# Order of the three partial products of a split matrix product: lo x hi first, then hi x lo, then hi x hi

**Trace summary.** The page is one execution under the profiler, slowest core; times in us unless marked ns, Lnnn a source line. Parts: engine busy times, 40 slices in busy tenths (PEclk is TensorE's granted clock), DMA queues, the critical chain, the costliest instruction groups (busy, mean ns, idle before and its releaser), DMA issues.

```text
span 1007.1 us, 12318 instructions
## 1 busy us (share of the span) xinstructions
PE 976.6 (97%) x4172; PEld 783.6 (78%) x4172; DVE 643.2 (64%) x957; ACT 437.2 (43%) x713; POOL 366.4 (36%) x300
## 2 busy tenths in 40 slices
PE   7699899999999999999999999999999999999998
PEld 3357667788888888888888888888888888888886
DVE  4789999974348974438975338975347984443433
ACT  3346666662216662216662125662225652222211
POOL 4659999850005850004860004760004770000000
PEclk9899999999999999999999999999999999999999
DMA  9653121000001000001000001000001000001001
GB/s 270 165 185 115 53 63 42 1 11 1 1 1 63 0 11 0 0 0 61 0 10 0 0 0 61 0 10 0 0 0 41 0 0 1 1 1 41 1 1 41
DMA packets 17848, 31.47 MB, mean 31 GB/s; under 512 B 3760, under 2 KB 13865, under 8 KB 17062
## 3 DMA queue, kind: packets, MB, share of 16 engines
q1 hardware_dynamic: 17816, 31.07, 10.2%
HBM read 21.79 MB, written 9.26 MB: 31 GB/s over the span
## 4 chain that ended last, share of the span: by engine, by line
PE 81%; POOL 1%; DVE 0%; ACT 0%; issue 0%; ACTq 0%
PE PS L415 27%; PE PS L416 27%; PE PS L417 27%; POOL g_lo L874 0%; DVE h L798 0%; POOL x_lo L235 0%; ACT neg L608 0%; DVE stage L768 0%; ACT g_hi L613 0%; ACT wo_hi L221 0%; ACT x_hi L581 0%; ACTq L612 0%; DVE a_sb L782 0%
## 5 line engine op out<-in xcount | busy, mean ns | idle before, releaser
L874 POOL TENSOR_TENSOR g_lo<-h,g_hi 128x502 fp32r<-128x502 f32 x192 | 257.5, 1362 | 430.0 <-ACT g_hi L613 430.0
L415 PE MATMUL PS<-g_lo,wo_hi 128*128 128x502 f32 x768 | 301.4, 393 | 11.1 <-POOL g_lo L874 7.6
L416 PE MATMUL PS<-g_hi,wo_lo 128*128 128x502 f32 x768 | 299.4, 390 | 0.0
L417 PE MATMUL PS<-g_hi,wo_hi 128*128 128x502 f32 x768 | 298.6, 389 | 0.0
L620 ACT ACTIVATE h<-PS 128x502 f32<-128x502 f32 x192 | 113.0, 591 | 354.7 <-PE PS L417 354.6
L806 DVE CAST g_hi<-h 128x502 fp32r<-128x502 f32 x192 | 80.5, 419 | 281.2 <-PE PS L417 278.6
L798 DVE SCALAR_TENSOR_TENSOR h<-neg,sign,h 128x502 f32<-128x502 f32 x192 | 191.3, 1036 | 26.6 <-ACT neg L608 26.6
L415 PEld LDWEIGHTS PS<-g_lo,wo_hi 128*128 128x128 f32 x768 | 144.4, 188 | 50.8 <-POOL g_lo L874 11.9
L417 PEld LDWEIGHTS PS<-g_hi,wo_hi 128*128 128x128 f32 x768 | 144.6, 188 | 30.0
L416 PEld LDWEIGHTS PS<-g_hi,wo_lo 128*128 128x128 f32 x768 | 144.6, 188 | 29.0
L608 ACT ACTIVATE neg<-h,slope 128x502 f32<-128x502 f32 x192 | 126.8, 708 | 68.6 <-DVE h L790 68.6
(11 more groups left out here) (84 smaller groups left out, 740.5 us busy)
## 6 DMA issues: line engine op xcount, KB each, us to landing
out_dram<-stage SPq DMA_DIRECT2D x12, 502.0 KB, 3.3
xin<-xfold_dram SPq DMA_DIRECT2D x4, 1032.0 KB, 14.8
stage<-w_out_dram SPq DMA_DIRECT2D x16, 256.0 KB, 3.1
uv_scratch<-uv_out SPq DMA_DIRECT2D x4, 753.0 KB, 6.1
uv<-uv_scratch SPq DMA_DIRECT2D x6, 502.0 KB, 4.0
w_raw<-w_in_dram SPq DMA_DIRECT2D x8, 256.0 KB, 7.3
stage<-w_in_dram SPq DMA_DIRECT2D x8, 256.0 KB, 2.9
xin<-xfold_dram SPq DMA_DIRECT2D x2, 975.6 KB
```

Source lines behind the costliest of these rows:

```text
L415: nc.tensor.matmul(dst, a_hi, b_lo, start=first, stop=False)
L416: nc.tensor.matmul(dst, a_lo, b_hi, start=False, stop=False)
L417: last = nc.tensor.matmul(dst, a_hi, b_hi, start=False, stop=final)
L874: nc.gpsimd.tensor_tensor(g_lo[:, i, s, :], h[:, i, s, :], g_hi[:, i, s, :].bitcast(F32), ALU.subtract).then_inc(lo1_done, 1)
```

**Starting point.**

| | before |
|---|---|
| median of 3 runs | 1005.72 us (1005.07 to 1006.09) |
| span of the profiled execution | 1007.1 us |
| TensorE matmuls (PE) | 976.6 us busy, 97%, x4172 |
| TensorE weight loads (PEld) | 783.6 us busy, 78%, x4172 |
| VectorE / ScalarE / GpSimd busy | 643.2 / 437.2 / 366.4 us |
| granted TensorE clock | full in 39 of 40 slices, 0.8 in one slice at the start |

**Computes.**

```python
def reference(x, w_in1, w_out1, alpha, w_in2, w_out2):   # cut
    X = np.fft.fft(np.fft.fft(x, axis=1), axis=2).real.astype(np.float32)
    x = X.reshape(6016, 256)
    h = x @ w_in1                                    # 256 -> 2048
    g = np.maximum(h, 0.0) + alpha * np.minimum(h, 0.0)
    x = g @ w_out1                                   # 2048 -> 256
    h = x @ w_in2
    g = h * (1.0 / (1.0 + np.exp(-h)))
    return g @ w_out2
```

**Modification.** The first two matmuls of `three` change places. The group's start flag goes to the new first one. The stationary operand's order goes from hi, lo, hi to lo, hi, hi, and the moving operand's from lo, hi, hi to hi, lo, hi. The last matmul, its flags and its increment stay, as do all waits.

```diff
             def three(dst, a_hi, a_lo, b_hi, b_lo, first=True, final=True, done=None):
 
-                nc.tensor.matmul(dst, a_hi, b_lo, start=first, stop=False)
-                nc.tensor.matmul(dst, a_lo, b_hi, start=False, stop=False)
+                nc.tensor.matmul(dst, a_lo, b_hi, start=first, stop=False)
+                nc.tensor.matmul(dst, a_hi, b_lo, start=False, stop=False)
                 last = nc.tensor.matmul(dst, a_hi, b_hi, start=False, stop=final)
                 if done is not None:
                     last.then_inc(done, 1)
```

**Outcome.** The edit hardly moved the run time (+0.37%).

With the new order the kernel takes 1009.98 us (1009.51 to 1011.19, 5 runs) against 1005.72 us: the ratio is 1.0037, with a 95% interval of 1.0024 to 1.005. The change made it slower by about 4 us.

What follows compares the result with a forecast made beforehand. The prediction took TensorE to bound the kernel, its matmuls already at the pace of one with its weight load hidden. Double load, moving operand and g_lo wait each counted 0 us, so the sum was 1005.7 us, range 1002.5 to 1007.7.

Steps and rivals of the forecast that it cites:

- The wait for g_lo: Before the whole triple, 7.6 us in 19 places: predicted to stay although the first matmul no longer reads g_lo, 0 us.
- the rival by which the second load of the same weights would be saved: In 1344 triples, a dropped second load starts its matmul earlier: at most 40 us saved, 965 us or more; chance 0.16.
- Loading the same weights twice in a row: In each triple the hi weights are loaded twice in a row, both times beside a running matmul: 0 us.
- the term for the order of the moving operand: In each triple the moving operand alternates where it used to repeat; a repeat was no shorter (0.23 against 0.22 us): 0 us.
- The rival on the slower side: Reloading weights still in use, or the alternating moving operand, costs 0.01 us per triple: 1019 us; chance of slower 0.08.

**Why the prediction was wrong.**

The prediction was 1005.7 us, no change, within 1002.5 to 1007.7 us; 1009.98 us came.

- **What was right.** TensorE bounds the kernel before and after, with the three matmuls in equal shares of the chain. The wait for g_lo, which stands before the whole triple, stayed at 7.6 us. No load was dropped (4172 loads for 4172 matmuls before and after), so the rival by which the second load of the same weights would be saved did not happen. Loading the same weights twice in a row costs nothing either: the order hi x lo, hi x hi, lo x hi (stationary x moving part), which loads the hi weights twice in a row, took 1.0004 (0.9994 to 1.0014) of the time before.
- **The step that failed** is the term for the order of the moving operand, put at 0 us because the step onto a repeated moving part was no shorter than the step onto another one. It compared two steps, 0.22 and 0.23 us, of a timeline that shows 10 ns, and asked only whether a repeat is cheaper. The pace was taken to be one fixed number, that of a matmul with its load hidden, and it is not. A matmul started every 228.26 instead of 227.09 ns. This cannot be seen at 10 ns, but between 230 and 1000 us TensorE never waits, and over the 3390 steps there it is 4.0 of the 4.3 us by which the median time rose.
- **The main cause.** How long a matmul holds TensorE depends on where its moving tile and the one before it start in SBUF. One matmul, repeated with TensorE alone, stepped 224.6 to 233.1 ns by the first column of its moving tile; with columns 0 and 32 in turn it stepped 223.9 ns, against 226.5 and 227.1 for each alone. In the kernel the tiles lie 502 columns (2008 bytes) apart, so they start at many different places, and moving parts in the sequence lo, hi, hi happen to run faster on them than hi, lo, hi. The two orders with lo, hi, hi (the one before among them) stepped 227.09 and 227.10 ns, two with hi, hi, lo 228.05 and 228.04 ns, the change 228.26 ns, whatever the weights did. When all moving tiles were put at one place of a 256-byte grid, both orders stepped 223.33 ns, at 0.9853 and 0.9847 of the time before with overlapping intervals: the effect of the order was gone.
- **Not a repeat, not contention.** An order that repeats the moving part and loads no weights twice (hi x hi, lo x hi, hi x lo) was slow all the same, 1.0038 (1.0023 to 1.0052). With TensorE alone, streams of 96 matmuls in which the moving part never changes within a triple were the longest of all for the x tiles (21.97 us against 21.80 in the order before) and the shortest for the uv tiles (21.65 against 21.75). With TensorE alone on the same tiles the change's order was still 1.6 to 3.9 ns per triple longer than the order before.
- **The rival on the slower side** named the alternating moving operand as one of two possible causes, at 10 ns per triple and 1019 us, with a chance of 0.08 for slower. It had the right operand and the wrong reason, since an order that repeats the moving part is slow too. The runs give 3.5 ns per triple (3 x 1.17); its price was the rounding of the rows and not a measurement.
- **By the Trainium skill**, "TensorE: Matmul & The Clock Gate", section "Back-to-back issue gap", the gap of an isolated matmul at the full clock follows from its width alone, N/2.4 + 2.5 ns. For 502 columns that is an estimate of 212 ns. Here 502 columns took 224.6 to 233.1 ns by the start of the moving tile alone, so the measurement decides.
- **Open.** What in the chip makes the start matter was not tried, nor why the kernel on the grid steps 223.33 ns where a stream with TensorE alone at the same place stepped 226.67 ns. The grid also moved tiles that other engines write and read, and whether all of the 15 us that it saved come from TensorE's own reads is not shown: with TensorE alone, tiles 512 columns apart were no faster than tiles 502 apart (226.6 and 226.4 ns).

**What to carry to other kernels.**

Where one engine runs an unbroken chain of thousands of equal instructions, 1 ns each changes the time: count instructions in long windows, and do not read the pace from two rows of a timeline. Before reordering matmuls, look at where their moving tiles start: a pitch of 512 columns in place of 502 with a common start was worth 1.5% here, three times the 0.48% that lay between the best and the worst order. It has to be measured, not assumed: with TensorE alone, tiles 504 columns apart stepped 232 ns in both orders, slower than at 502. A difference between orders on scattered tiles need not say anything about the order as such; put the tiles on one grid and see whether it stays.

**What the runs showed of the hardware.**

- With TensorE alone, a matmul of 502 fp32r columns, with its weight load hidden, stepped between 224.6 and 233.1 ns by the first column of its moving tile, and came back to 226.7 ns at 64, 128, 256, 512, 1024 and 2048 columns.
- The tile before counts too: two places in turn, 0 and 32 columns, stepped 223.9 ns, while each alone stepped 226.5 and 227.1 ns.
- Keeping one weight tile for all three matmuls of a triple saved nothing over changing it: 21.88 against 21.85 us for 96 matmuls of the x tiles with the same moving sequence.
- With the moving tiles on the grid, an operation of another engine ran shorter too: GpSimd's g_lo took 1234 ns instead of 1332 ns in the mean between 230 and 880 us.
